# Attention scores on TensorE: two heads stacked in one key tile, contracted over 64 rows each

**Profile.** How to read it: one execution, slowest core, us unless ns; L and a number is a source line. 1 busy time by engine, 2 the same in 40 slices (tenths; PEclk the granted TensorE clock), 3 DMA queues, 4 the chain that set the end, 5 groups by cost and what they waited for, 6 DMA issues and landing times.

```text
span 980.4 us, 15644 instructions
## 1 busy us (share of the span) xinstructions
PE 895.6 (91%) x5310; PEld 789.6 (81%) x5311; DVE 449.7 (46%) x846; ACT 410.6 (42%) x766; POOL 76.6 (8%) x119
## 2 busy tenths in 40 slices
PE   5999999924899999998998599999999999999994
PEld 5899999923688888876876488999998998999994
DVE  6855774563722222254246355344444443443451
ACT  4754774403522222254236254444434434443441
POOL 3010000000211111110110000100100100001001
PEclk9986996655999999999999799999999999999998
DMA  7875551036731111137219700200100200201100
GB/s 166 230 118 150 134 151 35 25 111 175 254 107 43 43 43 43 43 128 247 85 43 198 238 3 1 65 1 1 64 0 0 64 0 2 62 0 34 31 0 32
DMA packets 83590, 77.72 MB, mean 79 GB/s; under 512 B 57382, under 2 KB 61990, under 8 KB 83046
## 3 DMA queue, kind: packets, MB, share of 16 engines
q1 hardware_dynamic: 71876, 54.45, 20.3%
q0 software_dynamic: 5904, 16.54, 5.9%
q10 hardware_dynamic: 5780, 6.34, 2.3%
HBM read 60.77 MB, written 16.54 MB: 79 GB/s over the span
## 4 chain that ended last, share of the span: by engine, by line
PE 74%; DVE 7%; issue 5%; ACT 5%; DMA 5%; ACTq 1%; DVEq 1%; POOLq 0%; SPq 0%; POOL 0%
PE bank L787 19%; PE bank L789 19%; PE bank L788 19%; PE bank L686 3%; PE bank L610 3%; PE bank L714 2%; DMA y_sorted<-y_sb 2%; PE bank L799 2%; DMA token_by_slot<-sorted_tok 1%; PE bank L699 1%; PE bank L853 1%; PE bank L676 1%; DVE mx L1116 1%; PE bank L638 1%; PE bank L770 1%
## 5 line engine op out<-in xcount | busy, mean ns | idle before, releaser
L1077 ACT ACTIVATE above<-bank,minus 128x384 f32<-128x384 f32 x96 | 55.9, 582 | 167.9 <-DVE ramp L1334 167.9
L787 PE MATMUL bank<-wo_h,g_h 128*128 128x512 f32 x288 | 114.2, 396 | 0.7 <-DVE g_l L1342 0.6
L789 PE MATMUL bank<-wo_h,g_l 128*128 128x512 f32 x288 | 113.5, 394 | 0.0
L788 PE MATMUL bank<-wo_l,g_h 128*128 128x512 f32 x288 | 113.2, 393 | 0.0
L1338 DVE TENSOR_TENSOR ramp<-ramp,above 128x384 f32<-128x384 f32 x96 | 53.6, 558 | 103.8 <-ACT ramp L1078 103.8
L1279 DVE TENSOR_TENSOR hT_l<-bank,hT_h 128x512 fp32r<-128x512 f32 x46 | 31.7, 689 | 151.0 <-ACT hT_h L1002 151.0
L787 PE MATMUL bank<-w_h,xT_h 128*128 128x512 f32 x184 | 77.7, 423 | 12.5 <-DVE w_l L1269 12.3
L1334 DVE TENSOR_SCALAR ramp<-bank 128x384 f32<-128x384 f32 x96 | 53.3, 555 | 56.1 <-PE bank L789 56.1
L787 PE MATMUL bank<-w_h,hT_h 128*128 128x512 f32 x184 | 76.7, 417 | 1.7 <-DVE hT_l L1279 1.7
L1342 DVE TENSOR_TENSOR g_l<-ramp,g_h 128x384 fp32r<-128x384 f32 x96 | 53.6, 558 | 51.2 <-ACT g_h L1089 51.2
L789 PE MATMUL bank<-w_h,xT_l 128*128 128x512 f32 x184 | 74.3, 404 | 0.0
(11 more groups left out here) (195 smaller groups left out, 1762.0 us busy)
## 6 DMA issues: line engine op xcount, KB each, us to landing
raw<-in_moe_w SPq DMA_DIRECT2D x48, 512.0 KB, 6.1
y_sorted<-y_sb ACTq DMA_DIRECT2D x24, 256.0 KB, 2.0
yraw<-y_sorted SPq DMA_DIRECT2D x7, 768.0 KB, 4.6
qn<-in_q SPq DMA_DIRECT2D x32, 144.0 KB, 3.0
kn<-in_k SPq DMA_DIRECT2D x32, 144.0 KB, 3.3
win_raw<-in_moe_w_in SPq DMA_DIRECT2D x4, 1024.0 KB, 7.7
wout_raw<-in_moe_w_out SPq DMA_DIRECT2D x8, 512.0 KB, 9.8
vn<-in_v SPq DMA_DIRECT2D x16, 144.0 KB, 2.5
```

Of the source, the lines that this page charges most:

```text
L787: pe.matmul(dst, ah, bh, start=start, stop=False)
L788: pe.matmul(dst, ah, bl, start=False, stop=False)
L789: return pe.matmul(dst, al, bh, start=False, stop=stop)
L1077: nc.scalar.activation(above[f % 2], u_bank[f % 3][:, 0:TG], ACT.Relu, bias=minus1).then_inc(r_done, 1)
```

**Starting point.**

| what | value |
|---|---|
| runs of the kernel | 969.04, 978.77, 971.78 us, median 971.78 us |
| span of the profiled execution | 980.4 us |
| TensorE matmul busy, whole span | 895.6 us (91%) |
| VectorE busy | 449.7 us (46%) |
| ScalarE busy | 410.6 us (42%) |
| first transpose to last attention work | about 14 to 197 us |
| chain of waits, whole span | PE 74%, DVE 7%, issue 5%, ACT 5%, DMA 5% |

**Computes.**

```python
def _attn_ref(q, k, v) -> np.ndarray:                 # q, k, v: (4, 8, 576, 64) f32
    window = 32; dilation = 4; scale = 1.0 / np.sqrt(D)
    scores = scale * np.matmul(q, k.transpose(0, 1, 3, 2))
    rel = pos[:, None] - pos[None, :]
    mask_plain = (rel >= 0) & (rel < window)          # heads 0 to 3
    mask_dil = (rel >= 0) & (rel < window * dilation) & (rel % dilation == 0)   # heads 4 to 7
    scores = np.where(masks[None, :, :, :], scores, -1000000000.0)
    scores = scores - np.max(scores, axis=-1, keepdims=True)
    attn = np.exp(scores)
    attn = attn / (np.sum(attn, axis=-1, keepdims=True) + 1e-09)
    return np.matmul(attn, v)
...
x = attn_out.transpose(0, 2, 1, 3).reshape(2304, 512)
# one of 8 experts a token by argmax(x @ w_gate + modality_bias[modality_id]):
#   gate * (max(x @ w1[e], 0) @ w2[e]),     w1: 512 x 1024, w2: 1024 x 512
# then the dense part: h = x @ w_in; g = piecewise quadratic of h; out = g @ w_out,  d_ff 2048
```

**Patch.** KT becomes one tile a unit parity, with both heads' keys in it and no zeros but the first 32 columns. A score product reads only the 64 partitions of its head (or residue parity) of QT and KT. The four tiles of a quad are ordered so that two belong to the lower and two to the upper 64 rows; the lower ones go to one PSUM bank, the upper ones to another, and they are issued in turn, lower, upper, lower, upper. Each bank takes its own mask product, of half the columns. The scores so use four banks (two a quad, alternating); the transposed probabilities and the values have one bank each, and each must be emptied before the next quad's may be written. ScalarE copies keys in one instruction of 128 partitions instead of two of 64.

```diff
-        KT = [[at(WORK, f"KT{i}{half_}", [P, WINDOW + S], f32) for half_ in range(2)] for i in range(2)]
+        KT = [at(WORK, f"KT{i}", [P, WINDOW + S], f32) for i in range(2)]
...
-        m_edge = at(MASKS, "m_edge", [QP, 4, KP], bf16)
-        m_band = at(MASKS, "m_band", [QP, 4, KP], bf16)
-        m_diag = at(MASKS, "m_diag", [QD, 4, K0], bf16)
+        m_edge = at(MASKS, "m_edge", [QP, 2, KP], bf16)
+        m_band = at(MASKS, "m_band", [QP, 2, KP], bf16)
+        m_diag = at(MASKS, "m_diag", [QD, 2, K0], bf16)
...
-        bank = [ctx.enter_context(nc.psum_tensor(f"bank{i}", [P, 512], f32)).ap() for i in range(8)]
+        both = [ctx.enter_context(nc.psum_tensor(f"both{i}", [P, 2, 512], f32)).ap() for i in range(2)]
+        bank = [both[i // 2][:, i % 2, :] for i in range(4)] + [ctx.enter_context(nc.psum_tensor(f"bank{i}", [P, 512], f32)).ap() for i in range(4, 8)]
...
-                return u, j, QP, KP, [(h, 2 * j + i) for i in range(2) for h in range(2)]
+                return u, j, QP, KP, [(h, 2 * j + i) for h in range(2) for i in range(2)]
             h, t = j // 2, j % 2
-            return u, j, QD, (K0, K1)[t], [(h, t, r) for r in range(DIL)]
+            return u, j, QD, (K0, K1)[t], [(h, t, r) for r in (0, 2, 1, 3)]
...
-                dst = bank[n % 2]
                 if u < 2:
                     mask = (m_band if j else m_edge)[:, :, :]
                 elif nk == K0:
                     mask = m_diag[:, :, :]
                 else:
                     mask = m_band[0:QD, :, 0:K1]
-                nt = len(tiles)
-                pe.matmul(dst[0:nq, 0:nt * nk].rearrange("p (t c) -> p t c", t=nt), ident16[0:nq, 0:nq], mask, start=True, stop=False)
-                for i, tile in enumerate(tiles):
-                    if u < 2:
-                        rows, t = tile
-                        q0, k0 = QP * t, QP * t
-                    else:
-                        h, t, r = tile
-                        rows = r % 2
-                        q0 = HALF * h + CL * (r // 2) + QD * t
-                        k0 = WINDOW + HALF * h + CL * (r // 2) + V1 * t
-                    last = pe.matmul(dst[0:nq, i * nk:(i + 1) * nk], QT[u % 2][:, q0:q0 + nq], KT[u % 2][rows][:, k0:k0 + nk],
-                                     start=False, stop=(i == nt - 1))
+                dst = both[n % 2]
+                for rows in range(2):
+                    pe.matmul(dst[0:nq, rows, 0:2 * nk].rearrange("p (t c) -> p t c", t=2), ident16[0:nq, 0:nq], mask, start=True, stop=False)
+                for i in range(2):
+                    for rows in range(2):
+                        tile = tiles[2 * rows + i]
+                        if u < 2:
+                            q0 = k0 = QP * tile[1]
+                        else:
+                            h, t, r = tile
+                            q0 = HALF * h + CL * (r // 2) + QD * t
+                            k0 = WINDOW + HALF * h + CL * (r // 2) + V1 * t
+                        half_rows = slice(D * rows, D * (rows + 1))
+                        last = pe.matmul(dst[0:nq, rows, i * nk:(i + 1) * nk], QT[u % 2][half_rows, q0:q0 + nq], KT[u % 2][half_rows, k0:k0 + nk],
+                                         start=False, stop=(i == 1))
...
-                if not (isinstance(b, int) and b * QUADS + m < 2):
-                    pe.wait_ge(pt_ev, b * QUADS + (m - 1))
-                dst = bank[2 + m % 2]
+                if not (isinstance(b, int) and b * QUADS + m < 1):
+                    pe.wait_ge(pt_ev, b * QUADS + m)
+                dst = bank[4]
                 for i in range(len(tiles)):
                     last = pe.transpose(dst[0:nk, i * nq:(i + 1) * nq], probs[m % 2][0:nq, i * nk:(i + 1) * nk], ident[0:nq, 0:nq])
...
-                if not (isinstance(b, int) and b * QUADS + m < 2):
-                    pe.wait_ge(o_ev, b * QUADS + (m - 1))
-                dst = bank[4 + m % 2]
+                if not (isinstance(b, int) and b * QUADS + m < 1):
+                    pe.wait_ge(o_ev, b * QUADS + m)
+                dst = bank[5]
                 for i, tile in enumerate(tiles):
...
-                    nc.scalar.activation(KT[u % 2][0][0:D, c0:c0 + HALF], src[0:D, 0:HALF], ACT.Copy)
-                    nc.scalar.activation(KT[u % 2][1][D:P, c0:c0 + HALF], src[D:P, 0:HALF], ACT.Copy).then_inc(unit_ev, 1)
+                    nc.scalar.activation(KT[u % 2][:, c0:c0 + HALF], src[:, 0:HALF], ACT.Copy).then_inc(unit_ev, 1)
...
-                sc = bank[n % 2][0:nq, 0:nt * nk].rearrange("p (t c) -> p t c", t=nt)
-                nc.vector.reduce_max(mx[n % 2][0:nq, 0:nt], sc, AX).then_inc(mx_done, 1)
+                sc = both[n % 2][0:nq, :, 0:2 * nk].rearrange("p a (t c) -> p a t c", t=2)
+                top = mx[n % 2][0:nq, 0:nt].rearrange("p (a t) -> p a t", a=2)
+                nc.vector.reduce_max(top, sc, AX).then_inc(mx_done, 1)
                 if not (isinstance(b, int) and b * QUADS + n < 2):
                     dve.wait_ge(t_done, b * QUADS + (n - 1))
                 dve.wait_ge(mx_done, b * QUADS + (n + 1))
-                nc.vector.tensor_tensor(probs[n % 2][0:nq, 0:nt * nk].rearrange("p (t c) -> p t c", t=nt), sc,
-                                        spread(mx[n % 2][0:nq, 0:nt], nk), ALU.subtract).then_inc(sub_done, 1)
+                nc.vector.tensor_tensor(probs[n % 2][0:nq, 0:nt * nk].rearrange("p (a t c) -> p a t c", a=2, t=2), sc,
+                                        spread(top, nk), ALU.subtract).then_inc(sub_done, 1)
             def normalise(b, n, back):
                 m = n - back
                 u, j, nq, nk, tiles = quad(m % QUADS)
                 dve.wait_ge(pv_done, b * QUADS + (m + 1))
                 nt = len(tiles)
-                o = bank[4 + m % 2][0:nq, 0:nt * (D + 1)].rearrange("p (t c) -> p t c", t=nt)
+                o = bank[5][0:nq, 0:nt * (D + 1)].rearrange("p (t c) -> p t c", t=nt)
                 nc.vector.tensor_scalar(den[m % 2][0:nq, 0:nt], o[:, :, D], 1e-9, None, ALU.add).then_inc(den_done, 1)
                 dve.wait_ge(den_done, b * (2 * QUADS) + (2 * m + 1))
                 nc.vector.reciprocal(rec[m % 2][0:nq, 0:nt], den[m % 2][0:nq, 0:nt]).then_inc(den_done, 1)
                 r, src = spread(rec[m % 2][0:nq, 0:nt], D), o[:, :, 0:D]
                 if u < 2:
                     dst = xo_p[:, 2 * j:2 * j + 2, 2 * u:2 * u + 2, :]
-                    r, src = (a.rearrange("p (i h) d -> p i h d", i=2) for a in (r, src))
+                    r, src = (a.rearrange("p (h i) d -> p i h d", i=2) for a in (r, src))
                 else:
-                    dst = xo_d[:, j % 2, :, 2 * (u - 2) + j // 2, :]
+                    dst = xo_d[:, j % 2, :, 2 * (u - 2) + j // 2, :].rearrange("p (s a) d -> p a s d", a=2)
+                    r, src = (a.rearrange("p (a s) d -> p a s d", a=2) for a in (r, src))
                 nc.vector.tensor_tensor(dst, src, r, ALU.mult).then_inc(o_ev, 1)
...
-                for half_ in range(2):
-                    nc.vector.memset(KT[i][half_], 0.0).then_inc(kt_zero, 1)
+                nc.vector.memset(KT[i][:, 0:WINDOW], 0.0).then_inc(kt_zero, 1)
```

More of the change, by code:

```diff
@@ L491, in _ @@
                 nc.gpsimd.affine_select(out=m, in_=m, compare_op=ALU.is_ge, fill=MASKED, base=WINDOW,
-                                        pattern=[[0, 4], [-1, KP]], channel_multiplier=1).then_inc(cst, 1)
+                                        pattern=[[0, 2], [-1, KP]], channel_multiplier=1).then_inc(cst, 1)
             nc.gpsimd.affine_select(out=m_diag, in_=m_diag, compare_op=ALU.is_ge, fill=MASKED, base=0,
-                                    pattern=[[0, 4], [-1, K0]], channel_multiplier=1).then_inc(cst, 1)
+                                    pattern=[[0, 2], [-1, K0]], channel_multiplier=1).then_inc(cst, 1)
             pool.wait_ge(cst, 9)
             nc.gpsimd.affine_select(out=m_band, in_=m_band, compare_op=ALU.is_gt, fill=MASKED, base=0,
-                                    pattern=[[0, 4], [1, KP]], channel_multiplier=-1).then_inc(consts, 1)
+                                    pattern=[[0, 2], [1, KP]], channel_multiplier=-1).then_inc(consts, 1)
             nc.gpsimd.affine_select(out=m_edge, in_=m_edge, compare_op=ALU.is_gt, fill=MASKED, base=0,
-                                    pattern=[[0, 4], [1, KP]], channel_multiplier=-1).then_inc(cst, 1)
+                                    pattern=[[0, 2], [1, KP]], channel_multiplier=-1).then_inc(cst, 1)
             nc.gpsimd.affine_select(out=m_diag, in_=m_diag, compare_op=ALU.is_ge, fill=MASKED, base=WINDOW - 1,
-                                    pattern=[[0, 4], [1, K0]], channel_multiplier=-1).then_inc(consts, 1)
+                                    pattern=[[0, 2], [1, K0]], channel_multiplier=-1).then_inc(consts, 1)
             pool.wait_ge(cst, 10)
-            nc.gpsimd.memset(m_edge[:, 0:2, 0:WINDOW], MASKED).then_inc(consts, 1)
```

(5 more changed lines are left out.)

**Forecast.** TensorE was taken to bound attention; score products saving 16 to 25 us, less 5 for masks and 6 for row changes, plus 2 for key copies, net 7 to 16, taken as 9: 963 us, range 945 to 984.

**Effect.** Change in run time: +5.1%.

The kernel before took 974.66 us (median of 4 runs), the changed one 1039.49 us (median of 4). Over the runs at the lower of the two times that the changed kernel has (1022.49 and 1024.62 us; the others took 1054.36 and 1054.42 us), the ratio is 1.051, 95% interval 1.044 to 1.059.

What follows compares the result with a forecast made beforehand.

Steps and rivals of the forecast that it cites:

- with fewer busy columns TensorE is granted 0.50 for more of the stage: Attention stage: 40 us more at half clock would cost 23 us, 14 net of the gain, giving 986 us; chance 0.24.
- The net gain at equal clock: Attention stage: net saving of 7 to 16 us, taken as 9 us because VectorE would be next to bind.
- The score products: TensorE in attention: of about 50 us, half saved with full overlap, a third if only loading hides: 16 to 25 us.
- The changes between 64 and 128 rows: Around the scores, twice a quad: no row gave a price; 6 us of cost allowed.
- The additional mask products: Ahead of the scores in attention: 56 more mask products at 0.08 us each, costing 5 us.
- The keys' copies: Mask's wait for keys in attention: one copy instead of two shortens some of 5.9 us, by perhaps 2 us.
- The single banks: Transposed probabilities and values in attention: cost little, since the copy and normalising waited for were issued a step earlier.

**Why the prediction was wrong.**

The prediction was 963 us, 945 to 984; the kernel took 1039.49 us, and 1022.49 us at its fastest.

**The main cause** is TensorE's granted clock. With score products over 64 rows the clock falls at 61 us and stays at half, 1.2 of 2.4 GHz, for 182 us, to the end of the attention stage; before, its mean over the stage was 0.82, after it is 0.60. With the products put back to 128 rows and everything else of the change kept, except the keys' copies that go with them, the kernel took 974.31 us against 973.73 us for the one before. After attention both kernels need 777 us.

**The step that failed** is the clock. The sum that gave 963 us left the clock's pattern as it was, and the rival, "with fewer busy columns TensorE is granted 0.50 for more of the stage", had the right direction and the wrong size: 40 us more at half clock, 986 us, chance 0.24. There were 114 us more (182 against 68) where the clock rose at 16 us. Five of the changed kernel's eight runs took 1052 to 1058 us, and in the profiled one of them the whole stage, to 275 us, ran at half clock. The row that bore on it had been read: the kernel before fell to 0.50 in three stretches of the stage with all its 128 rows. With 64 rows in one kind of quad only, the clock still came back at times after it had fallen; in the changed kernel, with 64 rows in both, it did not come back within the stage. The Trainium skill says in TensorE: Matmul & The Clock Gate, section What's actually happening, that the low clock is the default and activity lifts it. The trace agrees with the direction, 0.82 down to 0.60, although TensorE was busy for 178 of the 182 us at half clock.

**The net gain at equal clock** was sized about right, 9 us forecast and an estimated 10 measured: over 17 quads at full clock in both kernels the changed one took 39.48 us instead of 42.45. Length times mean clock over the whole stage is no fair measure of it: that gives 153 us for the kernel before and 159 us for the one with its rows put back, which do the same products in the same 187 us. That the net came out right is partly luck, for its terms were off and offset each other.

**The score products** were put at half of their time saved as the upper bound, if lower and upper halves overlap fully, and a third if only the loading hides. Measured is full overlap: four products of the lower half alone took 1.09 us at half clock, eight of both 1.10, and with every product issued twice the eight more instructions added 0.43 us at full clock where eight over 128 rows take 0.88. But a group over 64 rows has a fixed part of 0.19 us at full clock, however many products it has, so a plain quad's eight took 0.62 us, 30% less and not 50%.

**The changes between 64 and 128 rows** were allowed 6 us. With the fixed part in the group, 0.09 us more in the masks ahead of it and 0.05 us in the transposes behind it, they come to 0.33 us in a plain quad and 0.3 in a dilated one, an estimated 17 us for the 56 quads at full clock. Among the terms of the sum this one was the most under-sized. That the change of rows is what costs this is argued from where it appears and not shown.

**The additional mask products** were put at 5 us and cost nothing: with the masks split and 128 rows kept, the two took 0.22 us in a plain quad, as the one did.

**The keys' copies** were put at a gain of 2 us. In the part of the stage at full clock, up to 61 us, TensorE's waits for the keys fell from 3.0 to 0.2 us; with the two copies put back they were 1.5 us there, so a part of that comes from elsewhere. Later the changed kernel ran at half clock and waited for no keys. **The single banks** cost 2.1 us of waits, little as forecast. Where more of the stage has full clock they cost more: with them alone on the kernel before, TensorE waited 6.5 us for the normalising, but less for the keys, and the stage did not end later.

**How far the mechanism is shown.** That the products over 64 rows bring the clock down: shown, by undoing them. That the dilated quads alone do so: shown, 999.86 us with 64 rows in them only. The plain ones alone: not shown, 986.41 us with a mean clock of 0.83 in the profiled stage. That more products over 64 rows help: every product issued twice took 1017.96 us, with the clock back at 1.0 for 24 and 17 us. That 128 rows start the clock: with the six plain quads of the first batch alone over 128 rows, all four runs took 1021 to 1023 us and none 1052 to 1058. That any added work would do is refuted: doubled mask products took the changed kernel to 1077.59 us and the kernel before to 997.81 us, and one fp32 product of 128 rows ahead of each quad left the clock at half from 64 to 262 us. Why the products over 64 rows do it stays open: it can be that each stands on half of the rows, or the fixed parts around each group. Zeros do not spoil it, since in the kernel before half of the 128 rows of every key tile are zeros.

**What to carry to other kernels.**

Before you make TensorE's products narrower, look at the clock of the stage: where the kernel already falls to half clock for parts of it, a change that takes array work away can cost far more than it saves, and zeros multiplied over 128 rows can be the faster way. Size that rival up to the whole stage at half clock, not only by a little more of it. Price what surrounds a packed group as well as the products in it: here 0.33 us a quad took back most of the 0.45 us that the overlap gave. And when added work is to hold the clock, measure it: here two kinds of filler cost more than they gave back, and issuing every product twice about broke even with the changed kernel, still 4.6% slower than the one before.

**What the runs showed that was not expected.**

- Two products on the two halves of the rows overlap in full, whether issued in turn or grouped (1.10 and 1.11 us for eight instructions at half clock). What takes the gain back is a fixed part of each group over 64 rows: it is 0.25 us at half clock and 0.19 at full clock for eight instructions and for 16.
- Two mask products of 256 columns took as long as one of 512, 0.22 us at full clock.
- The same program has two levels of time, 1023 and 1055 us, by whether the clock rises once at 16 us of the span. With 64 rows it varied from run to run (three of eight at the lower level); with 128 rows in the first six quads all four runs were at the lower one.
- A granted clock of 1.00 ahead of the first recorded rise says nothing: in a run at 1056 us the view shows 1.00 for the whole stage, and four transposes take 0.85 us instead of 0.49.
- With doubled mask products the changed kernel's clock did not rise in the profiled run's attention stage, although TensorE had more to do, and its four times lie close together (1070.99 to 1079.71 us).
